# Attention, soft experts and an expanded layer in one kernel: transposes moved to another wait, and one block worked in token halves

### Which function is being tuned?

```python
def _attn_ref(q, k, v, n_global, n_local):          # q, k, v: (4, 8, 768, 64)
    scores = (1.0 / np.sqrt(D)) * np.matmul(q, k.transpose(0, 1, 3, 2))
    # keep: the first 8 positions and a causal window of 96; a slope per head as bias
    scores = np.where(keep, scores + bias, -1e9)
    a = np.exp(scores - scores.max(-1, keepdims=True))
    return np.matmul(a / (a.sum(-1, keepdims=True) + 1e-9), v)

def _moe_ref(x, phi, w1, w2):                       # x (3072, 512), phi (512, 32)
    logits = x @ phi                                # w1 (8, 512, 1024), w2 (8, 1024, 512)
    d = softmax over tokens of logits
    slot_input = (d.T @ x).reshape(8, 4, 512)       # 8 experts, 4 slots each
    for e in range(8):
        slot_out[e] = np.maximum(slot_input[e] @ w1[e], 0.0) @ w2[e]
    c = softmax over slots of logits
    return c @ slot_out.reshape(32, 512)

def _moe2_ref(x, w_in, w_out):                      # w_in (512, 2048), w_out (2048, 512)
    r = np.maximum(x @ w_in, 0.0)
    return (r * r) @ w_out
```

### Which lines change?

The transposes for batches 2 and 3 both stand ahead of the second layer's first product of group 1, each followed by idle products (4 and 3), and three of the four idle products before the last slice are gone. `spread` lies elsewhere in memory, where w2's first expert lay, and is made after that layer is read. The spreading of the mix is cut in two, with the first `hidden` of the large stage between its halves; the first half block is taken through ReLU, square and high part by 128 tokens at a time. VectorE makes its second and fourth combined weights later, and seven idle products become one, two become none.

```diff
-        spread = at(REG_C, "spread", [P, 4, 6, SLOTS], F32R, start=24576)
+        spread = at(REG_A, "spread", [P, 4, 6, SLOTS], F32R, start=w2_at)
...
                 if g == 1:
                     copy_comb(2)
-                    for r, times in ((0, 0.0), (2, 1.0), (4, 0.0)):
-                        own(dve.tensor_scalar(spread[:, :, r:r + 2, :], ...), S2)
                     copy_comb(3)
...   # VectorE, after so_t_1
+            for r, times in ((0, 0.0), (2, 1.0), (4, 0.0)):
+                own(dve.tensor_scalar(spread[:, :, r:r + 2, :], ...), S2)
...
             wo_low(0, 0)
             copy_mix(1)
-            combine(0, (1,))
             plain_low(0, 0)
             plain_low_second(0, 0)
-            combine(0, (3,))
+            copy_mix(3)
+            combine(0, (1, 3))
             wo_low(0, 1)
-            copy_mix(3)
             plain_low(0, 1)
...   # ScalarE
+            def plain_high_halves(to):
+                act.wait_ge(h_ready, 1)
+                at_t = to * P
+                half = g_s[0][:, 0, :, at_t:at_t + P]
+                from_h = banks[:, 0:1024].rearrange("p (f n) -> p f n", f=GF)[:, :, at_t:at_t + P]
+                if to == 0:
+                    act.activation(half, from_h, ACT.Relu).then_inc(half_made, 1)
+                    act.wait_ge(half_made, 1)
+                    act.activation(half, half, ACT.Square).then_inc(half_made, 1)
+                    act.wait_ge(half_made, 2)
+                    act.activation(a_hi[:, 0, :, :], half, ACT.Copy).then_inc(hi_done, 1)
+                else:
+                    act.activation(half, from_h, ACT.Relu).then_inc(relu_done, 1)
+                    act.wait_ge(relu_done, 1)
+                    act.activation(half, half, ACT.Square).then_inc(squared, 1)
+                    act.wait_ge(squared, 1)
+                    act.activation(s_hi[:, 0, :, :], half, ACT.Copy).then_inc(hi_done, 1)
...
-            plain_high(0, 0)
-            plain_high_second(0, 0)
+            plain_high_halves(0)
+            plain_high_halves(1)
             wo_high(2)
...   # TensorE
+                if g == 1:
+                    parts(2)
+                    idle_products(4, 7)
+                    parts(3)
+                    idle_products(3, 7)
                 for f in range(FEC):
-                    if g == 1 and f in (0, FEC // 2):
-                        parts(3 if f else 2)
...
                         if g == 1 and j == 0 and f == FEC - 1:
-                            idle_products(4, 3)
+                            idle_products(1, 3)
...
-            for h in range(2):
+            def spread_mix(h):
...
             for u in range(2):
-                pe.wait_ge(mix_act, u + 1)
-                hidden(0, 0, u, True)
+                spread_mix(u)
+                if u == 0:
+                    pe.wait_ge(mix_act, 1)
+                    hidden(0, 0, 0, True)
+            pe.wait_ge(mix_act, 2)
+            hidden(0, 0, 1, True)
             pe.wait_ge(mix_dve, 1)
-            idle_products(2, 6)
             hidden(0, 1, 0, False)
-            idle_products(7, 6)
+            idle_products(1, 6)
             plain(0)
```

More of the change, by code:

```diff
@@ L275, in build @@
         relu_done = sem("relu_done")
+        half_made = sem("half_made")
         squared = sem("squared")
@@ L798, in _ @@
                     copy_comb(2)
-                    for r, times in ((0, 0.0), (2, 1.0), (4, 0.0)):
-                        own(dve.tensor_scalar(spread[:, :, r:r + 2, :], ident[:, :].rearrange("p (n s) -> p n s", n=4).unsqueeze(2)
-                                              .broadcast_to([P, 4, 2, SLOTS]), times, None, ALU.mult), S2)
                     copy_comb(3)
@@ L809, in _ @@
                                      bank[7][:, :].rearrange("p (c j r) -> p c j r", c=DC, j=4)[:, :, :, 0:SPE]), f"so_t_{g}")
+            for r, times in ((0, 0.0), (2, 1.0), (4, 0.0)):
+                own(dve.tensor_scalar(spread[:, :, r:r + 2, :], ident[:, :].rearrange("p (n s) -> p n s", n=4).unsqueeze(2)
+                                      .broadcast_to([P, 4, 2, SLOTS]), times, None, ALU.mult), S2)
             def blk(n, half):
```

### What did one profiled run look like?

The page is one execution under the profiler, slowest core; times in us unless marked ns, Lnnn a source line. Parts: engine busy times, 40 slices in busy tenths (PEclk is TensorE's granted clock), DMA queues, the critical chain, the costliest instruction groups (busy, mean ns, idle before and its releaser), DMA issues.

```text
span 504.6 us, 12853 instructions
## 1 busy us (share of the span) xinstructions
PE 480.8 (95%) x4608; PEld 398.9 (79%) x4608; DVE 363.3 (72%) x1026; ACT 346.3 (69%) x761; POOL 94.8 (19%) x223
## 2 busy tenths in 40 slices
PE   2999999999999998799899999999999999999996
PEld 1667677777667643337789999999999999999996
DVE  6687877787787661318989978777687777768782
ACT  2788897897898610016999887776777776777740
POOL 1555454545445403300000000000000000000000
PEclk9999999999999999989999999999999999999999
DMA  7699889884565799993001011010110101001011
GB/s 284 255 348 361 353 307 336 320 311 166 193 202 189 279 350 410 420 400 129 1 0 44 2 43 42 0 42 0 42 42 0 42 0 42 21 21 42 0 43 42
DMA packets 17979, 77.24 MB, mean 153 GB/s; under 512 B 2320, under 2 KB 2320, under 8 KB 14352
## 3 DMA queue, kind: packets, MB, share of 16 engines
q1 hardware_dynamic: 14720, 60.95, 32.8%
q10 hardware_dynamic: 3216, 15.73, 8.1%
HBM read 70.39 MB, written 6.29 MB: 152 GB/s over the span
## 4 chain that ended last, share of the span: by engine, by line
PE 80%; ACT 9%; DVE 5%; issue 3%; POOL 1%; DMA 1%; DVEq 0%; ACTq 0%; POOLq 0%
PE bank L1629 14%; PE bank L1628 14%; PE bank L1630 14%; ACT probs L1027 5%; PE bank L1288 5%; PE bank L1600 4%; PE bank L1276 4%; PE bank L1303 4%; PE bank L1557 3%; PE bank L1530 3%; PE bank L1308 2%; PE bank L1349 2%; PE bank L1328 2%; POOL probs L463 1%; DVE probs L553 1%
## 5 line engine op out<-in xcount | busy, mean ns | idle before, releaser
L1027 ACT ACTIVATE probs<-probs,nmax 128x232 f32<-128x232 f32 (+1 forms) x192 | 88.6, 463 | 31.0 <-DVE nmax L553 30.1
L463 POOL TENSOR_SCALAR probs<-probs,rden 128x232 f32<-128x232 f32 (+1 forms) x192 | 82.9, 452 | 88.6 <-DVE rden L562 88.6
L1628 PE MATMUL bank<-t_hi,s_hi 128*128 128x256 f32 x352 | 98.7, 280 | 0.0
L1629 PE MATMUL bank<-t_lo,s_hi 128*128 128x256 f32 x352 | 98.6, 280 | 0.0
L1630 PE MATMUL bank<-t_hi,s_lo 128*128 128x256 f32 x352 | 98.5, 280 | 0.0
L1150 ACT ACTIVATE g_s<-bank 128x1024 f32<-128x1024 f32 x48 | 48.9, 1022 | 30.2 <-PE bank L1600 30.2
L1179 ACT ACTIVATE s_hi<-s 128x512 fp32r<-128x512 f32 x88 | 55.0, 627 | 18.4 <-DVE s L954 14.6
L1628 PEld LDWEIGHTS bank<-t_hi,s_hi 128*128 128x128 f32 x352 | 66.5, 189 | 0.0
L1629 PEld LDWEIGHTS bank<-t_lo,s_hi 128*128 128x128 f32 x352 | 66.4, 189 | 0.0
L1630 PEld LDWEIGHTS bank<-t_hi,s_lo 128*128 128x128 f32 x352 | 66.4, 189 | 0.0
L877 DVE TENSOR_TENSOR s_lo<-s,s_hi 128x512 fp32r<-128x512 f32 x88 | 56.9, 687 | 6.8 <-DVE s L954 3.5
(11 more groups left out here) (194 smaller groups left out, 1025.8 us busy)
## 6 DMA issues: line engine op xcount, KB each, us to landing
qkv_s<-qkv_dram SPq DMA_DIRECT2D x15, 1028.0 KB, 7.3
qkv_s<-qkv_dram SPq DMA_DIRECT2D x16, 704.0 KB, 5.4
w_s<-w_dram ACTq DMA_DIRECT2D x5, 2048.0 KB, 12.0
w_s<-w_dram SPq DMA_DIRECT2D x13, 512.0 KB, 8.6
out_dram<-o_stage SPq DMA_DIRECT2D x24, 256.0 KB, 2.0
wo_raw<-w_out_dram SPq DMA_DIRECT2D x4, 1024.0 KB, 14.5
w_a<-w_dram SPq DMA_DIRECT2D x3, 1024.0 KB, 11.7
w_a<-w_dram SPq DMA_DIRECT2D x5, 512.0 KB, 6.4
```

What stands on the lines that cost most here:

```text
L463: last = pool.tensor_scalar(probs[:, v % 2, m, a, 0:w], probs[:, v % 2, m, a, 0:w], rden[:, v % 2, m, a:a + 1], 1.0, ALU.mult, ALU.mult)
L1027: act.activation(probs[:, v % 2, m, a, 0:w], probs[:, v % 2, m, a, 0:w], ACT.Exp, bias=nmax[:, v % 2, m, a:a + 1], scale=-1.0, accum_out=d ...
L1628: pe.matmul(OUT[n], hi, W_HI[n](at_f), start=(c == 0 and f == 0 and n in (0, 2, 4, 5)), stop=False, skip_group_check=True)
L1629: pe.matmul(OUT[n], hi, W_LO[n](at_f), start=False, stop=False, skip_group_check=True)
```

### How fast was the old version?

| | before |
|---|---|
| time, median of three | 506.81 us (506.44 to 506.99) |
| profiled execution: its own time | 506.44 us |
| its span | 504.6 us |
| TensorE products (PE) busy | 480.8 us, 95% |
| VectorE (DVE) busy | 363.3 us, 72% |
| ScalarE (ACT) busy | 346.3 us, 69% |
| GpSimd (POOL) busy | 94.8 us, 19% |

### What was expected?

It took weight arrival and TensorE's remaining work to bind from about 213 to 223 us, then ScalarE from 234 to 251: 506.8 - 1.8 - 0.3 = 504.7, plus 0.2 allowance, 504.9 us; range 503.6 to 506.6.

### Faster or slower?

The edit hardly moved the run time (-0.39%).

The kernel after takes 504.94 us (median of 7, 504.50 to 505.33) against 506.81 us (7 runs, 506.24 to 508.41): a ratio of 0.9961, 95% interval 0.9947 to 0.9975, that is 1.87 us less. The profiled execution took 504.66 us, its span is 502.9 us; PE is busy for 479.9 us, DVE for 363.8, ACT for 346.6.

A forecast was written before the change was run, and what follows sets the result against it.

The forecast's parts named there:

- The bound by the weights: Second layer, experts 4 to 7: weights don't come earlier, last product group starts at about 222.9 us, gain 1.8 us.
- The step that failed: Second layer: gaps between weight parts leave TensorE idle about 4 of 8 us.
- The strongest way to a slower kernel: Mix products behind the weights: clock drops to 0.5 for their 3.7 us, time 508.0 us; chance of slower 0.08.
- The large stage's part: Start of the large stage: first half ReLU 1.0 us earlier, six half-sized instructions 0.7 us more, ScalarE 0.3 us ahead.
- VectorE's delay: Large stage: VectorE waits for the second half before its combines, falls some 0.6 us behind, hidden by TensorE's waits on ScalarE.
- The allowance for the w_out block: First w_out block ahead of the large stage: 0.2 us added for its lateness and a partly lost clock.
- the first term: End of the second layer for experts 4 to 7: a gain of 1.8 us, the rest turning into waits.

The follow-up runs named there:

- this part alone: The kernel before with batch 2 and 3 transposes and seven idle products ahead of the second layer's first product, one idle product before its last slice: 505.15 us, ratio 0.9973.
- the large stage's part alone: The kernel after with the transposes and idle products of group 1 put back as in the kernel before: 507.16 us, ratio 0.9993.
- two kernels that kept the wait: The kernel after with group 1's transposes and idle products put back (507.16 us); the kernel before with one idle product, not four, before the last slice (506.20 us).

### Why was the prediction right, and where its steps missed?

**The main cause: the second layer's end was TensorE's, behind a low clock, and is now the weights'.** In the kernel before TensorE stood idle for 3.25 us before the first weights, got a granted clock of 0.50 from 215 to 217.5 us, and took 4.89 us for 32 products that take 3.62 at a clock of 1.00; behind them stood its own transposes (0.81 us) and idle products. The last slice (one eighth of that layer's inner dimension) so started at 224.61 us. Now it starts at 223.05 us, after a wait of 0.49 us for its weights. These 1.56 us are most of the measured 1.87; 0.26 more come from the large stage. With this part alone the kernel took 505.15 us (ratio 0.9973); with the large stage's part alone 507.16 (0.9993, the interval includes 1).

**The low clock was the larger part of it, and it varies.** From the first slice to the last it took 9.43 us before, 8.16 with the wait filled by 12 idle products and nothing moved, and 7.80 in the kernel after: the clock is 1.27 of the 1.63 us. With the wait filled the kernel took 505.70 us, a ratio of 0.9961 (0.9947 to 0.9975) to a kernel before that had a median of 507.55 us beside it. There the kernel before took 505.7 us in executions with a mean clock of 1.000, 507.6 at 0.997 and 508.7 at 0.993. So against a kernel before whose clock stays up little is left to gain: by the traces 0.36 us here and 0.26 in the large stage. The low stretch cost 1.3 us in the trace before, 2.6 and 2.9 us in traces of two kernels that kept the wait. In the first comparison the kernel before ranged from 506.24 to 508.41 us and the kernel after from 504.50 to 505.33; that the clock made this spread too is likely, but the clocks of those executions of the kernel before are not on record. The Trainium skill, TensorE: Matmul & The Clock Gate, section "HAM oscillation — how this bites in real kernels", says that a wait for the next operands' transfer between groups of products sends TensorE back to its lower clock, so that the next group starts cold. The trace shows the same course: 0.50, which is 1.2 of 2.4 GHz, behind 3.25 us of idling.

**The bound by the weights was right, its sum was not.** The prediction counted 3.0 us less of TensorE's work and clock loss and let only 1.8 us of it through, since 3.15 MB at 400 GB/s after the first part put the last slice at 222.9 us. By its own figures the bound lies at 223.1 (215.2, and 7.9 for the transfer) and the gain at 1.6. The last slice started at 223.05, 1.56 us earlier than before, so the term is 0.2 too large by a slip of the sum. The 3.0 us themselves were 2.8: 0.81 for the transposes, 1.27 for the clock, and 0.69 where 0.85 was counted for three idle products, as each took 0.23 us and not a quarter of the 1.13. What didn't come through, 1.2 us, became waits.

**The idle products ahead of the weights weren't needed in the one trace without them.** With those seven taken out the kernel took 504.81 us (ratio 0.9957), and the last slice started 7.81 us after the first, as with them (7.80). TensorE still idled there, but for 1.33 and 1.15 us and not once for 3.25, as the transposes split the wait, and the clock stayed at 1.00. So this doesn't show how much of a low clock the new waits would absorb; and whether the clock fell in that wait in the other executions isn't recorded.

**The step that failed: how long TensorE idles between the parts of the weights.** The strongest way to a slower kernel was that TensorE would idle about 4 of 8 us between the weights' parts and lose the clock for the mix products. No working is given for the 4 us, and the trace before speaks against them: 32 products (3.6 us at full clock) and 24 more (2.69 us) fill over 6 of the 7.9 us. A slice takes 0.86 us in the trace after; its records stand 0.43 us apart in two rows, and who takes one row for the slice halves its time. So the parts of the weights are nearly used up as they land: from 215 to 222.5 us TensorE is busy for 6.95 of 7.5 us, the clock stays at 1.00, and the 64 mix products take 3.66 us as before. The risk of 508.0 us rested on those 4 us.

**The large stage's part: right in sign, and near in size by the luck of two errors that cancel.** Forecast were 1.0 us earlier for the first ReLU, 0.7 us more for six half-sized instructions, 0.3 us net. Measured were 0.69, 0.43 and 0.26. The first was too large because the hidden product waits for ScalarE's first mix copy and then runs for 0.74 us, so the ReLU starts 0.34 us after ScalarE's second mix copy and not at once. The second was a fixed cost set too high: the four instructions took 3.31 us, the six 3.74. The Trainium skill, ScalarE: Activation LUTs, section "What ACT_TABLE_LOAD costs", gives 186 ns and 0.833 ns an element for an instruction with immediate scale and bias, and about 93 ns of overlap between neighbours. An estimate from that page puts two more instructions at 0.2 to 0.4 us; the trace's 0.43 us lies a little above it and decides. Of the six, the squares and the high parts wait for the one before and show no overlap with it (0.60 us from 231.67, the next at 232.30).

**Halving the tokens doesn't pay here.** With the new order kept and the first block taken whole, the kernel took 504.22 us (ratio 0.9945) and ScalarE needed 3.30 us for the block in place of 3.74. The halves bring TensorE's first w_out product forward by 0.35 us, but TensorE then waits 0.97 us for VectorE and again 0.84 us for ScalarE's last ReLU of this stage. That last wait is what the time hangs on: with the block whole, the hidden product behind it starts 0.31 us earlier. The intervals of the two kernels' ratios overlap, so it is the traces that decide.

**VectorE's delay was hidden, as forecast, but was twice as long.** Forecast were 0.6 us. Its low part of the second block starts 0.64 us earlier than before where ScalarE's work is 1.82 earlier, so it fell 1.18 us behind. That is about one combine of 1.22 us: before, VectorE made it while it waited for ScalarE's first high part, and now it stands behind the first block. TensorE waits 0.97 us for the low part, at 242.11 us, and then still arrives 0.84 us too early for ScalarE at 249.19.

**The allowance for the w_out block wasn't needed.** ScalarE starts on the block at 225.65 us, only 0.07 earlier than before, so it has lost 1.5 us of its lead; it is done at 227.56, and its next input comes at 227.88. The allowance of 0.2 us, meant for this and for a partly lost clock that didn't come, made up for the first term's excess of 0.2. That the total, 504.9 us against 504.94, is closer than its terms is luck.

### What carries over to other kernels?

Before filling a wait, compare two times: when the next operands land, and when the engine would be free. The next work starts at the later of them, so the gain ends where the operands land, however much work is moved. A stretch at half clock behind a long wait is a cost of its own that also makes run times scatter, and a dozen idle products in the wait removed it here as well as moving real work did. Cut work into halves only where the engine that does it isn't the one that the time hangs on.

### What was not expected of the hardware?

The low clock lasted differently from execution to execution of nearly the same code: the 32 products behind the same wait (3.25, 3.58 and 3.21 us of idling) took 4.89, 6.17 and 6.50 us, and the kernel before ranged over 4.3 us (504.85 to 509.15) in 19 runs. And two idle stretches of 1.33 and 1.15 us with 0.85 us of transposes between them left the clock at 1.00 in one trace, where one stretch of 3.25 us brought it to 0.50. The mean clock of an execution can mislead: in the trace without idle products ahead of the weights it was 0.998, and the clock was 0.62 from 501 to 502 us and 0.50 after, behind TensorE's last product at 498.95, where it costs nothing.
